# Two pairs of chunks in the head, the first pair's feed-forward in fp32, and products of zeros on TensorE

## The edit

Each attention step of a pair now has its own slot in a table (`STAGES`, `STAGES_OF`), and each pair its own lead (`LEADS`). The second pair has its own work buffers (`second`), laid over space that is not yet in use, and its loads go out at the beginning. The first pair's 16 feed-forward tiles multiply unsplit fp32 values (`xl_raw`, `w_raw`, `g_raw`); the weights' remainders are made from slot 3 on and not before slot 0. The feed-forward's result goes first to `xl_raw` and is split from there. At slots -56, -38 and -30 TensorE multiplies a tile of zeros, 5, 7 and 2 times. The tables are cut here.

```diff
-LEAD = 30
-SPAN = 29
+LEADS = (56, 72, 52, 36, 36, 36)
...
-HI_STAGE = (3, 3, 6, 8, 10, 11, 12, 15, 15, 19, 20, 22, 23, 24, 25, 26)
-LO_STAGE = (6, 6, 9, 11, 11, 13, 18, 19, 20, 22, 23, 24, 26, 27, 28, 29)
...
+HI_SLOT = (-46, -35, -34, -29, -25, -18, -10, -8, -6, 14, 15, 15, 21, 23, 24, 28)
+LO_SLOT = (3, 6, 6, 7, 9, 9, 9, 12, 14, 16, 17, 20, 25, 25, 28, 29)
+WARM = {-56: 5, -38: 7, -30: 2}
...
+        def work(p):
+            return second if p == 1 else (t0, t1, t2, t3, growth, b_q, b_ar, b_ai, b_k)
...
         def stages_at(g):
-            return [(p, g - (SF * p - LEAD)) for p in range(PAIRS) if 0 <= g - (SF * p - LEAD) < SPAN]
+            stages = [(p, g - SF * p + LEADS[p]) for p in range(PAIRS)]
+            return [(p, s) for p, s in stages if 0 <= s < LEADS[p] + LAG]
...
             def lo_piece(j):
                 dve.wait_ge(w_hi, j + 1)
+                dve.wait_ge(o_done, j + 1)
...
             def hidden(g):
                 for k in range(KC):
+                    if g < SF:
+                        mm = pe.matmul(dst, first_of(w_raw, j)[:, k, :], xl_raw[:, k, cols], start=k == 0,
+                                       stop=k == KC - 1)
+                        continue
                     pe.matmul(dst, w_l[:, k, :], xh[:, k, cols], start=k == 0, stop=False)
                     pe.matmul(dst, w_h[:, k, :], xl[:, k, cols], start=False, stop=False)
                     mm = pe.matmul(dst, w_h[:, k, :], xh[:, k, cols], start=False, stop=k == KC - 1)
...
+                if g < SF:
+                    pe.wait_ge(h_read, g + 1)
+                    for i in range(KC):
+                        mm = pe.matmul(dst[i], second_of(w_raw, j)[:, i * P:(i + 1) * P], g_raw[:, g % NG, :],
+                                       start=f == 0 and first[i], stop=f == n_f - 1, skip_group_check=True)
+                    mm.then_inc(o_done, 1)
+                    return
...
-            pe.wait_ge(loaded_c, 16)
-            for g in range(-LEAD, TILES):
+            pe.wait_ge(quiet_set, 1)
+            for g in range(-LEADS[0], TILES):
+                for _i in range(WARM.get(g, 0)):
+                    pe.matmul(o_s[:, 0:TB], quiet[:, 0:P], quiet[:], start=True, stop=True)
```

More of the change, by code:

```diff
@@ L117, in build @@
         am = sb("am", [P, H, P], F32, att)
+        ys_of = [sp[:].rearrange("p i t -> p (i t)")[:, c * DM:(c + 1) * DM] for c in range(B)]
         ys = am[:, 0:KC, :].rearrange("p h t -> p (h t)")
@@ L121, in build @@
         att.close()
+        second = [spare_h[:, i * B * DM:(i + 1) * B * DM].rearrange("p (b d) -> p b d", b=B) for i in range(6)] + [
+            xl_raw[:, i, PT:PT + B * DM].rearrange("p (b d) -> p b d", b=B) for i in range(KC)]
         exp_ = ExitStack()
@@ L160, in build @@
         done = {n: sem(n) for n in (
-            *[f"{n}{j}" for n in ("ld_ar", "ld_ai", "ld_q", "ld_k", "ld_v") for j in range(2)],
+            *[f"{n}{j}" for n in ("ld_ar", "ld_ai", "ld_q", "ld_k", "ld_v") for j in range(3)],
             "end_p", "end_l", "re2", "im2", "m2", "lnm2", "rmag", "lneps", "mag0", "halfmin", "logr", "row_l", "magerr",
@@ L458, in load @@
                 for cs, _n in parts(p):
-                    sy.dma_start(t[:, cs, :], pair[:, cs, :]).then_inc(done[f"{name}{cs.start}"], 16)
+                    sy.dma_start(t[:, cs, :], pair[:, cs, :]).then_inc(
+                        done[f"{name}{cs.start if p == 0 else 2 if p == 1 else 0}"], 16)
             def attention(p, s):
+                w0, _, _, _, _, w_q, w_ar, w_ai, w_k = work(p)
                 if s == 0 and p == 0:
                     for c in range(B):
-                        for t, src, name in ((b_ar, ar, "ld_ar"), (b_ai, ai, "ld_ai")):
+                        for t, src, name in ((w_ar, ar, "ld_ar"), (w_ai, ai, "ld_ai")):
@@ L480, in attention @@
[L480 to L487, removed]
+                if s == 8 and p == 1:
+                    load(w_k, kn, 1, "ld_k")
+                    load(w_q, qn, 1, "ld_q")
@@ new lines, in attention @@
+                q = p + 1 if p else 2
+                if p != 1 and q < PAIRS:
+                    if at(p, s, "tan", None if p else 1):
+                        wait(sy, "tan", p + 2)
+                        load(w_ai, ai, q, "ld_ai")
+                    if at(p, s, "theta", None if p else 1):
+                        wait(sy, "theta", p + 2)
+                        load(w_ar, ar, q, "ld_ar")
+                    if at(p, s, "k", 1):
+                        wait(sy, "k_im", 2 * p + 2)
+                        load(w_k, kn, q, "ld_k")
+                        wait(sy, "q_im", 2 * p + 2)
+                        load(w_q, qn, q, "ld_q")
@@ L573, in attention @@
             def attention(p, s):
[L574 to L584, removed]
+                w0, w1, w2, w3, w_g, _, w_ar, w_ai, _ = work(p)
@@ new lines, in attention @@
+                for cs, n in steps(p, s, "sq"):
+                    landed(act, "ld_ar", p, cs)
+                    wait(act, "sin", before(p))
+                    wait(act, "absf", before2(p))
+                    if p > 1:
+                        act.wait_ge(done["end_p"], 16 * (p if p > 2 else 1))
+                    act.activation(w0[:, cs, :], w_ar[:, cs, :], ACT.Square).then_inc(done["re2"], 1)
+                    landed(act, "ld_ai", p, cs)
+                    wait(act, "cos", before(p))
+                    act.activation(w1[:, cs, :], w_ai[:, cs, :], ACT.Square).then_inc(done["im2"], 1)
@@ L585, in attention @@
+                for cs, n in steps(p, s, "lnm2"):
                     if p == 0:
                         act.wait_ge(loaded_c, 16)
[L587 to L599, removed]
@@ new lines, in attention @@
+                    act.activation(w1[:, cs, :], w0[:, cs, :], ACT.Ln, bias=ln_bias).then_inc(done["lnm2"], 1)
+                for cs, n in steps(p, s, "rmag"):
+                    wait(act, "lnm2", n)
+                    wait(act, "k_e", before(p))
+                    act.activation(w_g[:, cs, :], w1[:, cs, :], ACT.Exp, scale=-0.5).then_inc(done["rmag"], 1)
+                for cs, n in steps(p, s, "lneps"):
+                    wait(act, "rmag", n)
+                    wait(act, "k_im", before2(p))
+                    wait(act, "q_im", before2(p))
+                    act.activation(w3[:, cs, :], w_g[:, cs, :], ACT.Ln, bias=one, scale=MAG_EPS
+                                   ).then_inc(done["lneps"], 1)
@@ new lines, in attention @@
+                for c in range(B):
+                    if at(p, s, "e_l", c):
+                        b_l = bank_of(p - 1, 7 + c)
+                        wait(act, "sum_l", 2 * p + c + 1)
+                        wait(act, "den", c + 1 if p == 0 else p + 2)
+                        act.activation(w_g[:, c, :], b_l[:, 0:DM], ACT.Exp, scale=-1.0).then_inc(done["exp_nl"], 1)
+                        act.activation(w3[:, c, :], b_l[:, 0:DM], ACT.Exp).then_inc(done["exp_l"], 1)
+                for c in range(B):
+                    if at(p, s, "end_l", c):
+                        b_l = bank_of(p - 1, 7 + c)
+                        act.copy(row_l[FIRST:FIRST + 1, c, :], b_l[LAST:LAST + 1, 0:DM]).then_inc(done["end_l"], 1)
@@ new lines, in attention @@
+                if at(p, s, "trig"):
+                    trig()
+                for cs, n in steps(p, s, "atan"):
+                    wait(act, "tan", n)
+                    act.activation(w0[:, cs, :], w0[:, cs, :], ACT.Arctan, scale=-1.0).then_inc(done["atan"], 1)
+                if p and at(p, s, "sin"):
+                    trig()
+                for cs, n in steps(p, s, "sin"):
+                    wait(act, "absf", 2 * p + cs.stop)
+                    wait(act, "q_e", n)
+                    wait(act, "q_im", before2(p))
+                    wait(act, "k_im", before2(p))
+                    if p == PAIRS - 1:
+                        act.wait_ge(decay_check, 1)
+                    act.activation(w3[:, cs, :], w0[:, cs, :], ACT.Sin, scale=TWO_PI).then_inc(done["sin"], 1)
+                    wait(act, "rden", n)
+                    act.activation(w2[:, cs, :], w1[:, cs, :], ACT.Sin, bias=half_pi, scale=-TWO_PI
+                                   ).then_inc(done["cos"], 1)
@@ L660, in hi_piece @@
+                if at(p, s, "log") or p and at(p, s, "sin"):
+                    natlog()
             def hi_piece(j):
@@ L665, in hi_of @@
                 act.wait_ge(h_read, g + 1)
-                if g >= NG:
-                    act.wait_ge(o_done, g - NG + 1)
+                act.wait_ge(o_done, g - NG + 1)
                 act.copy(gh[:, g % NG, :], sp[:, g % NH, :]).then_inc(g_hi, 1)
             natlog()
-            for g in range(-LEAD, TILES):
+            for g in range(-LEADS[0], TILES):
                 if g > SF and g % SF == LAG and g <= S_TILES + LAG:
@@ L674, in _ @@
                     act.wait_ge(o_done, (p + 1) * SF)
-                    act.copy(xh[:, :, p * PT:(p + 1) * PT], rows(o_s[:, 0:KC * PT])).then_inc(x2_hi, 1)
```

(164 more changed lines are left out.)

442 lines of the change are left out of this document (207 added, 235 removed).

## What the kernel has to compute

```python
mag = np.sqrt(a_re * a_re + a_im * a_im)
scale = np.minimum(mag, 0.999) / (mag + 1e-06)
a_re_n, a_im_n = (a_re * scale, a_im * scale)
for t in range(S):
    new_re = ar * S_re - ai * S_im
    new_im = ar * S_im + ai * S_re
    S_re, S_im = (new_re + kv, new_im)            # kv: outer product of k and v of step t
    y[:, :, t] = np.einsum('bhd,bhde->bhe', q[:, :, t], S_re)
...
h = x @ w_in
x = (np.maximum(h, 0.0) + np.log1p(np.exp(-np.abs(h)))) @ w_out
...
for e in range(E):
    h = np.maximum(x @ w1[e], 0.0)
    out += p[:, e:e + 1] * (h @ w2[e])
```

## The kernel as it stood

| what | before |
|---|---|
| time, median of 3 runs | 849.63 us (848.66 to 852.19) |
| the profiled execution: its time, its span | 852.25 us, 850.0 us |
| TensorE (PE) busy | 765.1 us, 90% |
| TensorE weight load (PEld) busy | 670.0 us, 79% |
| VectorE (DVE) busy | 378.8 us, 45% |
| ScalarE (ACT) busy | 348.2 us, 41% |
| mean granted TensorE clock | 0.959 of full speed |

### Its profile

The page is one execution under the profiler, slowest core; times in us unless marked ns, Lnnn a source line. Parts: engine busy times, 40 slices in busy tenths (PEclk is TensorE's granted clock), DMA queues, the critical chain, the costliest instruction groups (busy, mean ns, idle before and its releaser), DMA issues.

```text
span 850.0 us, 11104 instructions
## 1 busy us (share of the span) xinstructions
PE 765.1 (90%) x4436; PEld 670.0 (79%) x4436; DVE 378.8 (45%) x698; ACT 348.2 (41%) x646; POOL 87.1 (10%) x44
## 2 busy tenths in 40 slices
PE   1575989789799799799999999999999999999996
PEld 0464989789788798799998787787887877877874
DVE  5778656567657567644763212212222122122122
ACT  7665675666665855654752311131112311111110
POOL 0000000000000000000332400043012511010110
PEclk9996988999899998999999999999999999999998
DMA  9401101101101100000314102300032000000111
GB/s 315 155 1 56 39 20 38 38 5 53 38 1 57 38 1 20 1 1 1 122 30 145 43 1 69 105 1 13 0 97 77 1 12 13 1 13 0 50 38 40
DMA packets 41488, 37.15 MB, mean 44 GB/s; under 512 B 2808, under 2 KB 39896, under 8 KB 41432
## 3 DMA queue, kind: packets, MB, share of 16 engines
q1 hardware_dynamic: 41432, 36.39, 13.6%
HBM read 33.98 MB, written 2.38 MB: 43 GB/s over the span
## 4 chain that ended last, share of the span: by engine, by line
PE 68%; DVE 13%; ACT 11%; issue 6%; SPq 1%; DMA 1%; ACTq 0%; DVEq 0%
PE h_bank L1044 9%; PE h_bank L1046 9%; PE h_bank L1045 9%; PE x_bank L1078 7%; PE x_bank L1072 7%; PE x_bank L1069 7%; PE o_s L1069 3%; PE o_s L1072 3%; PE o_s L1078 3%; PE x_bank L949 2%; PE x_bank L1009 2%; PE x_bank L1003 2%; DVE yo L871 2%; DVE sp L840 2%; DVE t L699 2%
## 5 line engine op out<-in xcount | busy, mean ns | idle before, releaser
L1044 PE MATMUL h_bank<-xh,wl 128*128 128x256 f32 (+1 forms) x576 | 204.0, 354 | 7.3 <-DVE sp L845 7.2
L893 DVE SCALAR_TENSOR_TENSOR gel<-h_bank,geh 128x512 fp32r<-128x512 f32 x96 | 66.4, 692 | 307.5 <-ACT geh L687 307.5
L1046 PE MATMUL h_bank<-xh,wh 128*128 128x256 f32 (+1 forms) x576 | 196.7, 341 | 0.0
L1045 PE MATMUL h_bank<-xl,wh 128*128 128x256 f32 (+1 forms) x576 | 196.5, 341 | 0.0
L687 ACT ACTIVATE geh<-h_bank 128x512 fp32r<-128x512 f32 x96 | 57.4, 598 | 315.6 <-PE x_bank L1078 308.8
L1044 PEld LDWEIGHTS h_bank<-xh,wl 128*128 128x128 f32 x576 | 112.2, 195 | 21.5 <-DVE sp L845 7.3
L1045 PEld LDWEIGHTS h_bank<-xl,wh 128*128 128x128 f32 x576 | 112.2, 195 | 12.5 <-issue 0.3
L1046 PEld LDWEIGHTS h_bank<-xh,wh 128*128 128x128 f32 x576 | 112.0, 194 | 11.3
L546 POOL TENSOR_TENSOR wl<-w_raw,wh 128x768 fp32r<-128x768 f32 x32 | 58.9, 1843 | 576.7 <-ACT wh L662 576.7
L1069 PE MATMUL x_bank<-geh,wl 128*128 128x512 f32 x276 | 84.4, 401 | 2.8
L678 ACT ACTIVATE sp<-sp 128x256 f32<-128x256 f32 x96 | 40.0, 417 | 114.0 <-DVE sp L840 113.5
(11 more groups left out here) (112 smaller groups left out, 950.8 us busy)
## 6 DMA issues: line engine op xcount, KB each, us to landing
w_raw<-weights SPq DMA_DIRECT2D x96, 192.0 KB, 3.4
share<-shares SPq DMA_DIRECT2D x12, 256.0 KB, 3.2
b_ai<-im_rows SPq DMA_DIRECT2D x5, 384.0 KB, 3.4
b_ar<-re_rows SPq DMA_DIRECT2D x5, 384.0 KB, 3.7
b_k<-k_rows SPq DMA_DIRECT2D x5, 384.0 KB, 3.3
b_q<-q_rows SPq DMA_DIRECT2D x5, 384.0 KB, 3.9
b_v<-v_rows SPq DMA_DIRECT2D x5, 384.0 KB, 3.2
out_t<-acc SPq DMA_DIRECT2D x8, 192.0 KB, 2.4
```

The costliest lines, as they stand in the source:

```text
L893: dve.scalar_tensor_tensor(gel[:, g % NG, :], h_bank[g % NH][:], 0.0, geh[:, g % NG, :].bitcast(F32), ALU.max, ALU.subtract).then_inc(ge_l ...
L1044: pe.matmul(dst, w_l[:, k, :], xh[:, k, cols], start=k == 0, stop=False)
L1045: pe.matmul(dst, w_h[:, k, :], xl[:, k, cols], start=False, stop=False)
L1046: mm = pe.matmul(dst, w_h[:, k, :], xh[:, k, cols], start=False, stop=k == KC - 1)
```

## On the chip

The kernel now needs 6.5% less time.

The kernel after took 794.27 us (794.14 to 794.55, 4 runs) against 849.41 us of the kernel before (4 runs of the same kernel beside it): a ratio of 0.9346, 95% interval 0.9324 to 0.9367. The forecast was 821 us, in a range from 798 to 842. The profiled execution has a span of 792.1 us, with TensorE busy 95% of it and a mean granted clock of 0.984 (before: 90%, 0.959).

The account below looks back on a forecast made before the run. The bound was the order of work, not one engine. Start 62, then 58 + 8 + 6, then 292: last copy at 426 instead of 446, less perhaps 8; about 28 us off, so 821 us, range 798 to 842.

Parts of the forecast that it names:

- The second pair's chain beside the first, in the head: Head: the second pair's chain runs from its own buffers, so pair 0's 104 us should shrink towards a steady pair.
- a start of the first tile at 62: Head: the first tile starts later, near 62 us, since VectorE is already busy and gets more work.
- 58 for the first pair's 20 slots: First pair's tiles, after their start: its 20 slots were to take about 58 us.
- 8 for the fp32 products: First pair's 16 tiles: unsplit fp32 products cost TensorE more than split ones, 8 us over the tiles.
- 6 for the rest of the second pair: First pair's stretch: 6 us added for what is left of the second pair's work (pair 1).
- the 23 us of VectorE work: Head, 40 to 60 us: the second pair adds some 23 us to VectorE, already busy 14.24 of 20 us.
- The expert stage does not change: Expert stage, behind the last copy: its time was to stay as before.
- Then 292 as before: Five later pairs, first to last copy: 292 us as before, bringing the last copy to 426 instead of 446.
- less perhaps 8 for a better clock and earlier attention: Taken off the last copy's 426 us: perhaps 8 us for a better clock and earlier attention.
- The zeros cost nothing: Head: the products of zeros run where TensorE stands, so they cost no time.
- they would hold the clock at 1.00 as the tiles begin: End of the head: the products of zeros should hold TensorE's granted clock at 1.00 as the tiles begin.

## Afterwards

### Why the prediction was right about the side and wrong about the size

The main cause of what was measured: the span from the first pair's result to the last one's, five pairs, became 40.7 us shorter (292.2 to 251.5), because ScalarE's and VectorE's attention steps no longer come in groups in whose shadow TensorE waits, and its clock no longer falls behind those waits. With the steps of the last three pairs alone put back into groups, the kernel after took 816.2 us instead of 794.3; with the steps spread in the kernel before, at a longer lead, that took 831.9 instead of 849.7. So the runs show 18 to 22 of the 55 us for this cause; that it accounts for the rest of the 40.7 too is read from the waits in the traces. A further 18.5 us came in the head, and that is read from the traces alone.

- **The second pair's chain beside the first, in the head: right in its direction, and its sum was close by luck.** The prediction had the first pair's result copied out at 134 us: a start of the first tile at 62, and 72 behind it (58 for the first pair's 20 slots, 8 for the fp32 products, 6 for the rest of the second pair). It was at 135.8, against 154.3 before. The two parts were off by 8 and 10 us, in opposite directions. I took the first tile of the kernel before to start near 50, where TensorE was in fact still at the first pair's attention; the trace has it at 72.9, behind a wait of 12.5 us for the second pair's row correction. After, that wait is gone and the first tile starts at 54.0, earlier and not later; the 23 us of VectorE work that moved my start to 62 stood on no row. And 58 us is the time of a steady pair, which has 16 slots: 20 slots at that pace take 73, and 81 with the fp32 products. From the first tile to the copy it takes 81.4 us before and 81.8 after, so the whole gain of the head is the earlier start, and the first pair itself did not get shorter, although I had forecast that it would.
- **The expert stage does not change: right,** 403.5 and 404.8 us.
- **"Then 292 as before" for the five later pairs, less perhaps 8 for a better clock and earlier attention: this is the term that failed.** It measured 251.5. I had read these pairs as a steady state that the change does not touch, because TensorE was busy for most of it. But 24.3 of those 292 us were idle (267.95 busy), and behind the stops the products ran at the lower of the clock's two levels, 1.2 instead of 2.4 GHz, for a while. Two windows of the kernel before (us, TensorE busy and its products, granted clock, DMA share, GB/s) show a stop and what followed:

```profile
216.00:222.00 6.00, 1.71 (x11) 0.91 0.40 131
222.00:228.00 6.00, 6.00 (x31) 0.53 0.00 0
```

  The Trainium skill (TensorE: Matmul & The Clock Gate, "HAM oscillation — how this bites in real kernels") describes this as a TensorE that idles between bursts and starts the next one at the half clock; the trace agrees, with 0.53 behind the stop. In the first three of the five pairs, which carry 35.9 of the 40.7 us, 18.3 us were idle time, and 17.6 were the same number of products keeping TensorE busy for longer. An estimate from windows of half a microsecond puts some 13 of these 17.6 to the clock: TensorE was busy for 25.9 us there at a granted clock below 0.75, and in the kernel after for none. The other 4 to 5 us are not explained.
- **The table of slots, which gives each attention step its own place and which the prediction gave no term of its own, was the largest term that the runs show.** VectorE of the kernel before at the stop of 216 us, from its timeline (start us, us, engine, line, operation and tiles, how many), had four products of q and k in one group, and the tile's own steps behind it:

```profile
214.87 0.55 DVE L820 TENSOR_TENSOR qp<-b_q,t 128x384 f32<-128x384 f32 x1
215.33 0.55 DVE L821 TENSOR_TENSOR qp<-b_q,t 128x384 f32<-128x384 f32 x1
215.80 0.56 DVE L823 TENSOR_TENSOR kp<-b_k,t 128x384 f32<-128x384 f32 x1
216.27 0.55 DVE L824 TENSOR_TENSOR kp<-b_k,t 128x384 f32<-128x384 f32 x1
216.74 0.42 DVE L840 TENSOR_SCALAR sp<-h_bank 128x256 uint32<-128x256 uint32 x1
217.07 0.42 DVE L845 SCALAR_TENSOR_TENSOR sp<-h_bank,sp 128x256 f32<-128x256 f32 x1
...
217.54 0.39 PE L1044 MATMUL h_bank<-xh,wl 128*128 128x256 f32 x1 [1.54 <-DVE sp L845]
```

  TensorE's next tile waits 1.54 us for L845, which frees its PSUM tile and takes 0.42 us itself. On ScalarE a square of the next pair, the tile's activations and three copies follow without a gap, and the cast of the pair's result (L675), on which TensorE's second stop of 2.8 us hangs, begins only at 219.78:

```profile
216.27 0.82 ACT L584 ACTIVATE t<-b_ai 128x768 f32<-128x768 f32 x1
...
218.35 1.05 ACT L645 COPY qt<-x_bank 96x512 f32<-96x512 f32 x2
219.31 0.58 ACT L651 COPY kt<-x_bank 96x512 f32<-96x512 f32 x1
219.78 0.80 ACT L675 CAST xh<-o_s 128x768 fp32r<-128x768 f32 x1
```

  The Trainium skill (PSUM — Partial Sum Buffer, "Engine vs sequencer instructions") calls the queues of ScalarE and VectorE strictly first in, first out; the trace agrees, since L840 and L845 begin only when the 1.9 us of the group are over. The two engines were busy about 60% of the five pairs before and did as much in 251.5 us as in 292.2, so it was not the amount of their work that cost the time.
- **The zeros cost nothing: right. That they would hold the clock at 1.00 as the tiles begin was not borne out.** Without them the kernel took 794.2 us instead of 794.3, and the granted clock from 55 to 75 us was 0.91 with them and without.
- **Fp32 costs the first pair some 8 us: not told apart by a run.** That the first pair's stretch kept its 81 to 82 us, with TensorE busier in it (76.8 against 72.5 us), does not contradict it. Whether the unsplit products were needed to free the two other engines was not tried.
- **What stays open.** With three parts put back at once (for the last three pairs the groups of steps and TensorE's attention products in blocks of 16, and for all pairs the old way in which a result leaves PSUM) the five pairs took 281.3 us; the last 11 to the 292.2 of before belong to parts that no run took apart. These groups also stand elsewhere among the tiles than in the kernel before, and bring a wait of their own for the weights' remainders, so the sizes are not exact. No run took the second pair's own buffers or its early start away, so the gain of the head has no run of its own.

The reason that I held at first behind the result, the stop at the boundary between pairs (where one pair's result leaves PSUM and the next pair's output products wait for it), fell: with the old boundary put back alone the kernel after took 795.3 us, and with the new one alone in the kernel before that took 854.2 instead of 851.7. There the 12.0 us of wait for the result went, and 12.6 us for the copies of the turned queries came in its place.

### What to carry to other kernels

Before calling a stretch steady, divide it into its periods and read idle time and granted clock for each: here 9 to 12% of idle time and a clock of 0.90 to 0.97 hid 36 us in three periods of 201.5, on an engine that looked busy. Where engines run in program order, the slot of each step is a cost of its own: spread long element-wise steps so that what another engine waits for never stands behind a group, and judge a wait by what stands ahead of its releaser. Removing one wait while the steps ahead of the next one are still grouped can gain nothing, as it did here, since the next wait takes its place.

### What was not expected of the hardware

The granted clock that the profile shows for the first 50 us does not always fit the products. In the kernel before it is 1.00 from 0 to 60 us, but the chain (start us, us, what) has the same eight records of the score products take 1.84 us at 42.00, and 0.89 at 50.76:

```profile
42.00 1.84 PE x_bank L949 x8
...
50.76 0.89 PE h_bank L949 x8
```

TensorE was busy without a stop between the two. By these products it ran at its lower level at 42 us and at its upper one at 50.76, though the clock row says 1.00 for both. A clock of the beginning is better read from such a pair of equal products; by that reading the zeros cannot be said to have lowered the clock, though the windows of 0 to 40 us show 0.83 with them and 1.00 without.
